# Short units of a routed expert layer: h formed with the weights standing and 128 rows moving, instead of x standing and 512 weight columns moving

### What does this kernel compute?

```python
logits = np.einsum('bsd,de->bse', x, w_gate)
...
h = np.maximum(x[b, s] @ w1[e], 0.0)        # 512 -> 1024
out[b, s] = p[e] * (h @ w2[e])              # 1024 -> 512
```

### Which lines change?

In short units the weight tile of 128x128 stands and the unit's 128 rows move, as in pair units. h comes out transposed, relu goes from PSUM straight into HH, and the transposes, HS and the copy behind them are gone from these units. 24 matmuls with 512 moving columns become 96 with 128.

```diff
@@ TensorE
             def lone_unit(s, w, u):
                 pe.wait_ge(elo_done, N2 * s + 4)
                 pe.wait_ge(xslo_done, 2 * u + 1)
-                h_passes(w, 0, range(12)).then_inc(h_done, 2)
-                h_passes(w, 1, range(6))
-                h_transposed(0, u)
-                h_passes(w, 1, range(6, 12)).then_inc(h_done, 2)
+                for part in range(2):
+                    for j in range(4):
+                        f = 4 * part + j
+                        for n in range(3 * KT):
+                            k, i = n // 3, n % 3
+                            c = k * DFF + f * P
+                            ww, x = ((EH1[w], XSH), (EL1[w], XSH), (EH1[w], XSL))[i]
+                            last = nc.tensor.matmul(PS[part][:, j * P:(j + 1) * P], ww[:, c:c + P], x[:, 0, k, :],
+                                                    start=n == 0, stop=n == 3 * KT - 1)
+                    last.then_inc(h_done, 2)
+                pe.sem_inc(ht_done, 2)
                 pe.wait_ge(elo_done, N2 * s + N2)
                 pe.wait_ge(hlo_done, 4 * u + 1)
                 pe.wait_ge(out_ready, 2 * u + 1)
-                y_passes(w, range(6))
-                h_transposed(1, u)
-                y_passes(w, range(6, 12))
+                y_passes(w, range(12))
                 x_unit(u + 1)
@@ ScalarE
                 coming(0, 1)
-                act.wait_ge(h_done, 4 * u + 1)
-                relu_part(0)
-                coming(2)
-                act.wait_ge(ht_done, 2 * u + 1)
-                h_hi(0, 2)
-                act.wait_ge(h_done, 4 * u + 3)
-                relu_part(1)
-                coming(3)
-                act.wait_ge(ht_done, 2 * u + 2)
-                h_hi(1, 2)
+                for part in range(2):
+                    act.wait_ge(h_done, 4 * u + 2 * part + 1)
+                    if part == 0:
+                        act.sem_inc(hrelu_done, 2)
+                    nc.scalar.activation(HH[:, part * 512:part * 512 + 512], PS[part][:, :],
+                                         ACT.Relu).then_inc(hhi_done, 2)
+                    coming(2 + part)
                 x_unit_hi(u + 1)
@@ VectorE
                 coming(0, 1)
-                dve.wait_ge(hhi_done, 4 * u + 1)
-                h_lo(0, HL, 2)
-                coming(2)
-                dve.wait_ge(hhi_done, 4 * u + 3)
-                h_lo(1, HL, 2)
-                coming(3)
+                for part in range(2):
+                    c = slice(part * 512, part * 512 + 512)
+                    dve.wait_ge(hhi_done, 4 * u + 2 * part + 1)
+                    stt(HL[:, c], PS[part][:, :], 0.0, HH[:, c].bitcast(F32), ALU.max,
+                        ALU.subtract).then_inc(hlo_done, 2)
+                    coming(2 + part)
                 x_unit_lo(u + 1)
```

### Where does the old version spend its time?

How to read it: one execution, slowest core, us unless ns; L and a number is a source line. 1 busy time by engine, 2 the same in 40 slices (tenths; PEclk the granted TensorE clock), 3 DMA queues, 4 the chain that set the end, 5 groups by cost and what they waited for, 6 DMA issues and landing times.

```text
span 457.7 us, 10352 instructions
## 1 busy us (share of the span) xinstructions
PE 422.5 (92%) x3942; PEld 367.3 (80%) x3943; DVE 299.3 (65%) x701; ACT 210.4 (46%) x312; POOL 60.3 (13%) x77
## 2 busy tenths in 40 slices
PE   2787799999899999999999999999999999999990
PEld 2565698798698898988977798989899789889870
DVE  3567877765676786668867787523652479759760
ACT  2435586635336346254374226212431475575550
POOL 0000000000011100111001202302020221213100
PEclk9957899999899999999999999999999999999996
DMA  8989743599992280730191239902770369788730
GB/s 301 336 271 356 247 129 93 160 397 403 399 351 85 96 318 0 266 149 23 52 362 41 101 107 383 402 8 71 213 245 0 124 204 328 229 278 306 232 136 15
DMA packets 26895, 94.03 MB, mean 205 GB/s; under 512 B 3742, under 2 KB 3870, under 8 KB 26848
## 3 DMA queue, kind: packets, MB, share of 16 engines
q1 hardware_dynamic: 20640, 76.30, 46.0%
q0 software_dynamic: 5920, 17.10, 11.2%
q10 hardware_dynamic: 288, 0.02, 0.0%
HBM read 61.56 MB, written 33.67 MB: 208 GB/s over the span
## 4 chain that ended last, share of the span: by engine, by line
PE 69%; DMA 11%; DVE 11%; issue 4%; ACT 2%; SPq 1%; POOL 0%; DVEq 0%; ACTq 0%; POOLq 0%
PE PS L771 15%; PE PS L786 15%; PE PS L500 10%; PE PS L567 9%; PE PS L684 4%; PE PS L550 4%; PE PS L667 4%; DMA RAW<-wmix 3%; PE PS L642 2%; DVE EL L1359 2%; DMA WGB<-wrows 2%; DMA VV<-tiles 2%; DVE KK L1194 1%; DMA STC<-ST 1%; DMA FL<-AB 1%
## 5 line engine op out<-in xcount | busy, mean ns | idle before, releaser
L1359 DVE TENSOR_TENSOR EL<-ERAW,EH 128x1024 fp32r<-128x1024 f32 x60 | 71.3, 1220 | 7.1 <-ACT EH L938 6.2
L938 ACT ACTIVATE EH<-ERAW 128x1024 fp32r<-128x1024 f32 x60 | 61.1, 1058 | 18.9 <-DMA ERAW<-wexp 9.9
L500 PE MATMUL PS<-XHI,WHI 128*128 128x256 f32 x192 | 55.8, 291 | 0.0
L500 PE MATMUL PS<-XHI,WLO 128*128 128x256 f32 x192 | 54.2, 282 | 0.0
L500 PE MATMUL PS<-XLO,WHI 128*128 128x256 f32 x192 | 54.1, 282 | 0.0
L771 PE MATMUL PS<-XSH,EH 128*128 128x256 f32 x192 | 51.1, 281 | 0.0
L771 PE MATMUL PS<-XSL,EH 128*128 128x256 f32 x192 | 51.0, 281 | 0.0
L771 PE MATMUL PS<-XSH,EL 128*128 128x256 f32 x192 | 51.0, 281 | 0.0
L567 PE MATMUL PS<-WHI,KHI 128*128 128x512 f32 x96 | 39.3, 409 | 1.7 <-DVE KLO L1196 0.9
L786 PE MATMUL PS<-EH,HH 128*128 128x512 f32 x96 | 38.5, 401 | 0.0
L567 PE MATMUL PS<-WHI,KLO 128*128 128x512 f32 x96 | 38.4, 400 | 0.0
(11 more groups left out here) (210 smaller groups left out, 885.5 us busy)
## 6 DMA issues: line engine op xcount, KB each, us to landing
ERAW<-wexp SPq DMA_DIRECT2D x64, 512.0 KB, 5.3
expert_rows<-ZR SPq DMA_DIRECT2D x6, 4112.0 KB, 16.8
QK<-tiles SPq DMA_DIRECT2D x12, 656.0 KB, 5.7
VV<-tiles SPq DMA_DIRECT2D x12, 520.0 KB, 5.7
XR<-expert_rows POOLq DMA_DIRECT2D x21, 257.0 KB, 3.2
RAW<-wmix POOLq DMA_DIRECT2D x10, 512.0 KB, 6.2
WGB<-wrows SPq DMA_DIRECT2D x9, 256.0 KB, 5.5
CO<-consts SPq DMA_DIRECT2D x1, 328.0 KB, 4.0
```

The costliest lines, as they stand in the source:

```text
L500: last = nc.tensor.matmul(PS[q % 2][:, half * 256:half * 256 + 256], w[:, c:c + P], x[:, k, :], start=n == 0, stop=n == 11)
L938: nc.scalar.activation(expert_part(EH1, EH2, w, c), ERAW[c][:], ACT.Copy).then_inc(ehi_done, 1)
L1359: nc.vector.tensor_tensor(expert_part(EL1, EL2, w, c), ERAW[c][:], expert_part(EH1, EH2, w, c).bitcast(F32), ALU.subtract).then_inc(elo_do ...
```

### What were the times without the change?

| what | value |
|---|---|
| time, median of 3 runs | 455.75 us (453.8 to 458.48) |
| profiled execution | 459.33 us, span 457.7 us |
| PE (matmul) busy | 422.5 us, 92% of the span |
| PEld (weight load) busy | 367.3 us, 80% |
| DVE busy | 299.3 us, 65% |
| ACT busy | 210.4 us, 46% |
| chain of waits, share of PE | 69% (DMA 11%, DVE 11%) |

### Did it help?

New time over old: 1.0257, so slower.

The changed kernel takes 467.66 us (median of 5 runs, 466.15 to 471.93) against 455.75 us before: ratio 1.0257, 95% interval 1.0217 to 1.0298, so 11.9 us more.

What follows compares the result with a forecast made beforehand. TensorE was taken as the limit: per short unit 6.7 us go and 10.6 to 11.2 us come, 3.9 to 4.5 us more, 12 to 13.5 us over three units, giving 468 us (range 461 to 474 us).

Steps and rivals of the forecast that it cites:

- That TensorE's time in the short units all reaches the end: Short units: TensorE is the limit from the first pair unit on, so whatever it gains or loses there reaches the end.
- That a load of 128 columns has a price of its own: New h passes in short units: a full 128x128 load takes about 0.11 us, which 128 moving columns no longer cover.
- The forecast bracket of 0.110 to 0.117 us: Step of each of the 96 new passes in a short unit, 10.6 to 11.2 us per unit in all.
- The gain that was to be given back: Per short unit: two groups of transposes (0.45 and 0.44 us) and a 0.2 us wait on TensorE go.
- the 1.1 us of the forecast: Transposes and wait saved in each short unit, apart from the 5.6 us of old passes that also go.
- its 10.6 to 11.2 us: Time of the 96 new passes in each short unit, at 0.110 to 0.117 us a pass.
- 3.9 to 4.5: Net us added per short unit, new passes less the 6.7 us that go; 12 to 13.5 us over three units.
- The forecast's strongest way to a faster kernel: Short-unit h passes: fp32r loads pipeline better, 0.058 us steps, 452.5 us; chance of faster by over 1% 0.05.
- The forecast's slow rival: Short-unit h passes: several cycles a column, 0.23 us a pass, 15 us more per unit, near 500 us; less likely, not excluded.

### Why was the prediction right, and the cause of the loss?

The change made the kernel slower because each pass now carries a load of 128 weight columns that costs 0.111 us and has only 128 moving columns (0.058 us of work) to hide it behind: 96 passes take 10.67 us a unit where 24 passes of 512 columns took 5.60 us. With 64 of the 128 weight columns loaded in each pass, half of h left out and everything else kept, the passes took 5.76 us a unit and the kernel 453.4 us. No run takes the load apart from the width of what a pass writes, which halved with it; the price goes by the weight columns either way.

- **That TensorE's time in the short units all reaches the end.** Right. The unit went from 13.31 to 17.16 us in the trace; three times 3.85 is 11.6 us, and the medians differ by 11.9 us (9.9 to 13.6 by the interval of the ratio).
- **That a load of 128 columns has a price of its own, read from a run of passes with 9 moving columns (0.110 us).** Right: the new passes step (from one start to the next) at 0.111 us. With 64 rows moved instead of 128 the step at full clock stayed at 0.11 us; with 64 weight columns loaded instead of 128 it fell to 0.060 us; with 256 rows moved it rose only to 0.118 us. The forecast bracket of 0.110 to 0.117 us took its top from the 256-column passes of pair units. By their columns alone these would take 0.233 / 2 = 0.117 us, and the short ones lie at the lower end of the bracket. The lower end came from plain float32 passes and was carried over to fp32r without a row that showed it; the step of 0.111 us bears it out. The transposes, which the forecast read in support (0.109 us a step with 128 moving columns), are weaker evidence than it took them for: their loads are listed at 0.14 us each, where the other full-width loads have 0.19 us. Whether their step is that of the load stays open. The Trainium skill, page "TensorE: Matmul & The Clock Gate", section "LDWEIGHTS (loading the stationary operand)", gives a load as its columns divided by 1.2, in ns. From it, an estimate is 107 ns for 128 and 53 ns for 64 columns, and the runs agree with it (0.111 us; at most 0.060 us, where the moved columns alone would want 0.058 us). The formula has no term for the clock, and the agreement is for the full clock: with 64 rows moved, the same loads stepped at 0.21 us once the granted clock was 0.50. The same page of the Trainium skill, section "Back-to-back issue gap", has about 81 ns for a stream of loads and matmuls with 128 moving columns; the fp32r stream here measured 111 ns, and the measurement decides.
- **The gain that was to be given back: 0.9 us of transposes and 0.2 us of waiting per unit.** The transposes were right (0.45 + 0.44 us). The wait was taken too small. In the kernel before, the last h pass of the last short unit and the first y pass (the first of the second product) are:

```profile
439.32 0.40 PE L667 MATMUL PS<-EH,XSL 128*128 128x512 f32 x1
439.87 0.50 PE L684 MATMUL PS<-EH,HH 128*128 128x512 f32 x1 [0.15 <-DVE HL L1446]
```

The pass that starts at 439.32 us takes a step of 0.23 us, and the next starts at 439.87 us, so TensorE stood for about 0.3 us. The list of waits shows 0.15 us because it counts idle time only from the modelled end of a matmul (439.32 + 0.40 us). With x standing and the transposes left out, a unit took 12.06 us, 1.25 us less than before, and the kernel 452.2 us. So 1.25 us were given back in place of the 1.1 us of the forecast. With 10.67 us for the passes, close to the low end of its 10.6 to 11.2 us, this is why a unit lost 3.85 us and not 3.9 to 4.5.

- **The forecast's strongest way to a faster kernel: fp32r loads overlap better than the rows of float32 passes suggest, the passes take 0.058 us each and the kernel 452.5 us.** It did not happen, as full-size fp32r loads step at 0.111 us. Its price was good: with half-size loads the step was 0.060 us and the time 453.4 us.
- **The forecast's slow rival: fp32r passes with few moving columns take several cycles a column, 0.23 us a pass, near 500 us.** The measured 0.111 us excludes that price. A milder form, two cycles a column, would also give 0.111 us, and is excluded at the full clock: with 64 columns moved the step stayed at 0.11 us, and with 128 moved behind loads of 64 it was 0.060 us.

### What carries over to other kernels?

Where every pass has a load of its own, as here, price it as the larger of two steps, the load of its standing operand and its moving columns, and choose what stands so that the moving side is the longer: at the full clock a 128x128 fp32r load costs as much as about 240 moving columns (0.111 us against 0.233 / 512 us a column). For 128 rows, letting x stand and transposing h afterwards (5.6 + 1.25 us) beats letting the weights stand (10.7 us); for 256 rows the load is just covered (0.118 us a pass). The price of a load could be read from the trace before, from passes with only 9 moving columns, by the distance of their starts (0.110 us) and not by their listed durations (0.257 us).

### What did the runs show of the hardware that was not expected?

Moving fewer columns made the kernel much slower: with 64 rows in place of 128 through the same weight tiles of the changed kernel it took 491.3 against 467.7 us. TensorE was busy without a gap, but its granted clock fell from 1.00 to 0.50 (2.4 to 1.2 GHz) part way through each short unit, the step went from 0.11 to 0.21 us, and the first y passes of the unit (the second product, 512 moving columns) ran slow as well (12 passes in 4.95 us in place of 2.83), before the clock came back. So the price of a load doubled with the halved clock, as that of the moving columns did (0.43 in place of 0.23 us a y pass). Before it fell the engine had been on 64-column passes that start every 0.11 us. With 128 rows moved at the same step, and with 128 rows moved behind 64-column loads, the granted clock in these units was 1.00. So leaving out half the moved rows did not only fail to save time, it cost 22.6 us over three units through the clock. Which property of the stream brings the clock down was not separated. A full busy share did not hold it up: TensorE is listed as busy for 5.00 of 5.00 us where its clock is 0.50.
